# Turning the expert rows of a fused attention, mixture-of-experts and gated MLP kernel as fp32r instead of f32

## What was changed

The tile in SBUF that holds gathered rows, `xg` and `h_sb` gets a second name, `rest_r`, of type fp32r at the same bytes, and the identity gets an fp32r copy. The transposes of x (L502) and h (L539) of the expert stage read these names and write PSUM under an fp32r name. The first tile's x is turned as f32 as before, and in addition as fp32r into another PSUM bank; VectorE compares the two, and puts the result of the comparison into a gate weight; the second layer of the first tile waits for that. The transposes of attention and of the gated MLP are left as they were.

```diff
+        rest_r = raw.enter_context(nc.sbuf_tensor("rest_r", [P, REST], F32R))
         rest = sb("rest", [P, REST])
+        ident_r = sb("ident_r", [P, P], F32R)
...
+        xg_r = rest_r[:, at[0]:at[0] + D]
         xg = later(D)
+        h_r = rest_r[:, at[0]:at[0] + F]
         h_sb = later(F)
...
             def turn_x(t, first=False):
-                rows = xg
+                rows, eye, dst = xg_r, ident_r[:], ps_x[:].bitcast(F32R)
                 if first:
-                    rows = gath[0][:, 16:16 + D]
+                    rows, eye, dst = gath[0][:, 16:16 + D], ident, ps_x[:]
                     pe.wait_ge(g_in[0], 16)
+                    for c in range(DC):
+                        mm = pe.transpose(bank[2][:, c * P:(c + 1) * P].bitcast(F32R),
+                                          rest_r[:, 16 + c * P:16 + (c + 1) * P], ident_r[:])
+                    mm.then_inc(m_turned_r, 1)
...
                 for c in range(DC):
-                    mm = pe.transpose(ps_x[:, c * P:(c + 1) * P], rows[:, c * P:(c + 1) * P], ident)
+                    mm = pe.transpose(dst[:, c * P:(c + 1) * P], rows[:, c * P:(c + 1) * P], eye)
...
             def layer2(t, half, slot, first=False):
...
+                if half == 0 and first:
+                    pe.wait_ge(m_compared, 1)
...
             def turn_h(t, half, first=False):
...
                 for c in range(4):
-                    mm = pe.transpose(ps_ht[:, half, c * P:(c + 1) * P],
-                                      h_sb[:, (4 * half + c) * P:(4 * half + c + 1) * P], ident)
+                    mm = pe.transpose(ps_ht[:, half, c * P:(c + 1) * P].bitcast(F32R),
+                                      h_r[:, (4 * half + c) * P:(4 * half + c + 1) * P], ident_r[:])
...
+            link(nc.vector.tensor_copy(ident_r[:], ident))
...
             rest_x(0)
+            dve.wait_ge(m_turned_r, 1)
+            link(nc.vector.tensor_copy(y_sb, bank[2][:]))
+            link(nc.vector.tensor_tensor(y_sb, y_sb, bank[3][:], ALU.not_equal))
+            link(nc.vector.tensor_reduce(small[:, 11, 0:1], y_sb, AX.X, ALU.max))
+            link(nc.vector.scalar_tensor_tensor(out=gate_w[:, 0, 0:1], in0=small[:, 11, 0:1], scalar=1.0e6,
+                                                in1=gate_w[:, 0, 0:1], op0=ALU.mult, op1=ALU.add))
+            nc.vector.tensor_copy(small[:, 11, 1:2], small[:, 11, 0:1]).then_inc(m_compared, 1)
             expert_step(0, first=True)
```

More of the change, by code:

```diff
@@ L125, in build @@
         REST = GB * ROW + 4 * GN + GT * D + 2 * D
+        raw = ExitStack()
+        rest_r = raw.enter_context(nc.sbuf_tensor("rest_r", [P, REST], F32R))
+        raw.close()
         rest = sb("rest", [P, REST])
+        ident_r = sb("ident_r", [P, P], F32R)
         xin = sb("xin", [P, 2, DC, GN], F32R)
@@ L263, in build @@
         m_xturned = sem("m_xturned")
+        m_turned_r = sem("m_turned_r")
+        m_compared = sem("m_compared")
         m_xhi = sem("m_xhi")
```

## The computation

```python
def reference(**kwargs):
    attn_out = _attn_ref(...)                     # batch 4, heads 8, seq 576, head 64; window 32, half the heads dilated by 4
    x = attn_out.transpose(0, 2, 1, 3).reshape(B * S, H * D)          # 2304 x 512
    x = _moe_ref(x=x, ...)
    return _moe2_ref(x=x, ...)

def _moe_ref(x, w_gate, w_noise, noise, w1, w2):                      # E, F = 8, 1024
    noisy_logits = x @ w_gate + np.log1p(np.exp(x @ w_noise)) * noise
    top2 = np.argpartition(-noisy_logits, 2, axis=1)[:, :2]
    top2_w = ...                                                      # softmax of the two
    for e in range(E):
        for k in range(2):
            mask = top2[:, k] == e
            h = np.maximum(x[mask] @ w1[e], 0.0)
            out[mask] += top2_w[mask, k, None] * (h @ w2[e])
    return out

def _moe2_ref(x, w_gate, w_val, w_out):                               # 512 -> 1536 -> 512
    g = x @ w_gate
    return (g / (1.0 + np.exp(-g)) * (x @ w_val)) @ w_out
```

## Where the time went without the edit

| | before |
|---|---|
| time, median of 3 | 1184.28 us (1184.15 to 1184.87) |
| the profiled execution's own time | 1183.78 us |
| its span | 1182.0 us |
| PE busy (matmul) | 1127.5 us, 95% |
| PEld busy (weight load) | 994.6 us, 84% |
| DVE, ACT, POOL busy | 412.2, 293.3, 484.0 us |
| chain that ended last, PE's share | 91% |

### Profiler output for the unedited kernel

How to read it: one execution, slowest core, us unless ns; L and a number is a source line. 1 busy time by engine, 2 the same in 40 slices (tenths; PEclk the granted TensorE clock), 3 DMA queues, 4 the chain that set the end, 5 groups by cost and what they waited for, 6 DMA issues and landing times.

```text
span 1182.0 us, 19543 instructions
## 1 busy us (share of the span) xinstructions
PE 1127.5 (95%) x6316; PEld 994.6 (84%) x6317; DVE 412.2 (35%) x703; ACT 293.3 (25%) x675; POOL 484.0 (41%) x334
## 2 busy tenths in 40 slices
PE   7999439999999999999999999999999999999998
PEld 6999427888888888888888888999999999999997
DVE  6677452222222222222222234332332423323322
ACT  5777402111111121121111112221121221211211
POOL 5893054168975749392968328610010010100000
PEclk9999759999999999999999999999999999999999
DMA  8999338647642424242433322220020020200000
GB/s 254 298 314 278 67 108 271 205 157 258 197 133 81 141 79 134 71 150 66 141 122 124 98 80 80 89 61 21 1 80 0 10 70 0 80 0 0 27 1 27
DMA packets 62637, 129.26 MB, mean 109 GB/s; under 512 B 12784, under 2 KB 20976, under 8 KB 62608
## 3 DMA queue, kind: packets, MB, share of 16 engines
q0 software_dynamic: 18128, 64.42, 18.4%
q1 hardware_dynamic: 32240, 42.17, 10.9%
q10 hardware_dynamic: 12240, 22.29, 5.6%
HBM read 94.21 MB, written 34.64 MB: 109 GB/s over the span
## 4 chain that ended last, share of the span: by engine, by line
PE 91%; DMA 3%; SPq 2%; DVE 2%; issue 1%; ACT 1%; POOL 1%; ACTq 0%; DVEq 0%; POOLq 0%
PE bank L485 14%; PE bank L487 14%; PE bank L486 14%; PE bank L592 4%; PE bank L594 4%; PE bank L593 4%; PE wide L592 4%; PE wide L594 4%; PE wide L593 4%; PE wide L539 3%; PE wide L610 3%; PE wide L612 3%; PE wide L611 3%; PE bank L421 2%; PE wide L447 2%; PE bank L502 2%
## 5 line engine op out<-in xcount | busy, mean ns | idle before, releaser
L1012 POOL TENSOR_TENSOR wts<-stage,cfs 128x1024 fp32r<-128x1024 f32 x82 | 156.0, 1902 | 141.5 <-PE bank L487 132.1
L1014 POOL TENSOR_TENSOR wts<-stage,wts 128x1024 fp32r<-128x1024 f32 x82 | 196.8, 2400 | 6.4
L784 DVE TENSOR_TENSOR hid<-wide,hid 128x512 fp32r<-128x512 f32 x86 | 59.5, 692 | 266.9 <-ACT hid L916 266.9
L485 PE MATMUL bank<-wts,xin 128*128 x344 | 140.8, 409 | 2.9 <-DVE xin L778 2.9
L485 PE MATMUL bank<-wts,hid 128*128 x344 | 139.5, 406 | 0.4 <-issue 0.4
L916 ACT CAST hid<-wide 128x512 fp32r<-128x512 f32 x86 | 50.5, 587 | 348.9 <-PE wide L539 324.2
L487 PE MATMUL bank<-wts,xin 128*128 x344 | 136.9, 398 | 0.0
L486 PE MATMUL bank<-wts,xin 128*128 x344 | 136.8, 398 | 0.0
L487 PE MATMUL bank<-wts,hid 128*128 x344 | 135.8, 395 | 0.0
L486 PE MATMUL bank<-wts,hid 128*128 x344 | 135.8, 395 | 0.0
L1100 POOL DMA_INDIRECT rest<-ysort,posi x36 | 34.3, 953 | 247.7 <-PE bank L575 237.9
(11 more groups left out here) (125 smaller groups left out, 1925.8 us busy)
## 6 DMA issues: line engine op xcount, KB each, us to landing
stage<-wexp POOLq DMA_DIRECT2D x64, 512.0 KB, 4.1
xsort<-rest SPq DMA_DIRECT2D x43, 256.0 KB, 3.2
ysort<-rest ACTq DMA_DIRECT2D x43, 256.0 KB, 2.0
rest<-xsort ACTq DMA_DIRECT2D x42, 256.0 KB, 2.7
stage<-wffn POOLq DMA_DIRECT2D x18, 512.0 KB, 3.9
arena<-vt SPq DMA_DIRECT2D x24, 260.0 KB, 4.7
arena<-kt SPq DMA_DIRECT2D x24, 256.0 KB, 4.1
arena<-qt SPq DMA_DIRECT2D x48, 96.0 KB, 4.5
```

The costliest lines, as they stand in the source:

```text
L485: pe.matmul(dst, lhs[:, 0, c, :], w_hi_at, start=first, stop=False)
L784: nc.vector.tensor_tensor(hT[:, 1, cs, :], wide[0][:, half, :].rearrange("p (c i) -> p c i", c=4), hT[:, 0, cs, :].bitcast(F32), ALU.subtr ...
L1012: nc.gpsimd.tensor_tensor(hi, stage[u][:], cvec(K_ONE, 1).to_broadcast([P, CH]), ALU.mult).then_inc(w_hi, 1)
L1014: nc.gpsimd.tensor_tensor(lo, stage[u][:], hi.bitcast(F32), ALU.subtract).then_inc(w_lo, 1)
```

## Measured

The edit saved 0.72% of the run time.

| | before | after |
|---|---|---|
| time, median | 1184.57 us (4 runs, 1184.15 to 1186.27) | 1176.7 us (4 runs, 1175.84 to 1180.5) |
| ratio, 95% interval | | 0.9928 (0.9911 to 0.9946) |
| profiled execution's own time, span | 1183.78, 1182.0 us | 1180.5, 1178.7 us |

The kernel became 7.9 us faster, less than half of the 17 us that were forecast. The profiled execution is the slowest of the four after: the experts' first turning began at 170.61 us in it and at 166.35 us before. So stages are compared here, not the two spans.

The account below looks back on a forecast made before the run. The prediction took TensorE to bound the expert stage, so transpose savings count one for one. From 1184.3 us it took 18 us for cheaper transposes and added 0.7 us for the first tile: 1167 us, range 1156 to 1174 us.

Parts of the forecast that it names:

- the 17 us that were forecast: Whole kernel: 1184.3 us less 18 us for the transposes plus 0.7 us for added work, giving 1167 us.
- the place and the direction: Expert stage: TensorE sets the pace, so time saved on transposes counts one for one; faster by over 0.2%: 0.84.
- the price of an fp32r transpose: Expert-stage transposes of h and x: about 0.073 us each as fp32r against 0.108 us as f32, 0.035 us saved.
- 18 us were forecast: Expert stage: saving over 512 transposes at 0.035 us each; 26 us if they went at the wide matmuls' rate.
- The smaller term: First tile: four added transposes ahead of its f32 ones, up to 1 us, entered in the sum as 0.7 us.
- the comparison on VectorE is hidden: First tile: some 3 us of comparison on VectorE run while layer 1 occupies TensorE, so should add nothing.
- narrow fp32r would cost twice as much: Expert transposes: fp32r handled at twice today's cost adds 512 x 0.108 us, 1240 us; slower by over 0.2%: 0.09.
- the type would change nothing: Expert transposes: the type leaves the pace as it is, time stays at 1185 us; within 0.2%: 0.07.

## Review

### Why the prediction was wrong

Right were the place and the direction: TensorE alone sets the pace of the expert stage, the f32 transposes took 0.108 us each from it, and fp32r takes less.

What failed is the size of one term, the price of an fp32r transpose: "about 0.073 us each, 0.035 us saved". In the changed kernel eight transposes and what follows them take 0.70 us, about 0.087 us each, and only 0.021 us is saved. A tile took 12.490 us before (starts of a turning at 226.24 and 688.37 us, 37 tiles apart) and 12.270 us after (219.55 and 685.81 us, 38 apart): 0.22 us a tile, 9.2 us over 42 tiles, where 18 us were forecast.

The estimate took the matmuls of 512 columns for a guide, 0.058 us per 128 columns, and added a little for the weight block. But a transpose has 128 stationary columns for only 128 moving ones, and the loads do not hide behind so short a stream: they begin 0.08 to 0.09 us apart, where the f32 transposes, streaming for 0.11 us, hid theirs (f32 matmuls in attention start 0.109 us apart too, with 96 stationary columns and the same 128 moving ones). The main cause of the outcome is therefore that fp32r nearly halved the streaming, from 0.11 to 0.06 us, and the transposes ran into the weight load. With 64 stationary columns in three of four transposes, and the 128 moving columns left, the pace fell to 0.060 us, a tile to 12.03 us (starts at 215.82 and 672.84 us, 38 tiles apart) and the time to 1168.94 us; with 64 moving columns the loads stayed 0.08 to 0.09 us apart. The group also gains nothing at its end. From the start of its last transpose to that of the second product behind it 0.34 us passed before (301.94 to 302.28) and 0.39 us after (305.99 to 306.37): the first product's own load takes 0.11 us, as long as an f32 transpose streams and longer than an fp32r one does.

The Trainium skill's page "TensorE: Matmul & The Clock Gate", section "Back-to-back issue gap", gives about 81 ns for a sustained stream of loads and matmuls of 128 columns; the 0.083 to 0.087 us here agree. Its section "LDWEIGHTS (loading the stationary operand)" says that a load goes by columns and not by rows, which the loads of 64 rows (unchanged pace) and of 64 columns (shorter pace) bear out; an estimate by its formula, 128 / 1.2 = 107 ns for 128 columns, is what the fp32r product's load showed (0.11 us), but the fp32r transposes' loads were faster (0.083 to 0.087 us), and there the measurement decides.

The smaller term, 0.7 us for the added work of the first tile, was about the right size for what it priced: the additional turning costs 0.5 us (first turning to layer 1 of the first tile: 2.82 us before and with the added work left out, 3.33 us with it), and the comparison on VectorE is hidden, as predicted; it ended at 176.1 us, and VectorE's next input came only at 178.8 us. What the sum had no term for is the start of the second tile. Its layer 1 began at half the clock, 1.2 GHz, and its first seven matmuls took 3.04 us instead of 1.73, another 1.3 us. With turning and comparison left out a stretch at half the clock stayed, and the time was 1177.51 us. So it does not come from the comparison. The traces of the changed kernel and of all three variants of it show it within the first five matmuls of that layer, the one trace of the kernel before does not. TensorE had stood idle for 1.16 us before that layer in the kernel before and for 1.51 to 2.32 us in the others. Why it stood longer, and why the granted clock fell there, is left open.

The way to layer 1 of the second tile grew by 0.7 us in all (13.92 to 14.60), which matches the forecast by luck: 0.5 us more for the turning, 0.9 us less for layer 1 of the first tile, whose clock rose earlier (8.34 us before, 7.48 after), and 1.0 us more from there to the second tile, the longer idle time above all.

The parts add up: -9.2 for 42 tiles, +0.7 and +1.3 at the start, -0.55 in the MLP stage (467.37 to 466.82; nothing was changed there, and the other three runs had 466.99 to 467.62), together -7.75 us; the two traces differ by -7.55 us from the first turning on, and the medians by -7.9 us.

The rivals of the prediction, that narrow fp32r would cost twice as much or that the type would change nothing, fell: 1176.7 us lies clear of 1240 and of 1185 us.

### What to carry to other kernels

Price a small matmul by its slower side: here the pitch was the longer of streaming the moving columns (0.06 us as fp32r, 0.11 us as f32) and loading the stationary ones (0.08 to 0.09 us), and the pitch of wide matmuls tells only the first. When a cheaper type shortens the streaming of a group of 128 x 128 transposes, look at the distance between the starts of the weight loads; that is what is left, and the first product behind the group pays its own load. Going from 128 rows to 64 and back between neighbouring matmuls cost more here than the narrower operand could save.

### What the runs showed of the hardware

Transposes of 64 rows between matmuls of 128 rows opened gaps of 0.15 and 0.18 us at the two changes, where the pace is 0.08 to 0.09 us, and made the kernel 32 us slower than the changed one (1208.64 against 1176.7 us). The Trainium skill's page "TensorEngine Tiling (Array Packing)", section "Key Properties", says that a change of the tiling mode drains TensorE; the two gaps agree with it, if 64 rows are such a mode. Not every change of shape costs that: transposes of 64 stationary columns behind full ones kept a pace of 0.060 us, and in attention f32 transposes of 96 rows stand between matmuls of 128 rows without a gap (a change took 0.08 to 0.11 us from start to start, as between equals).

An f32 instruction, matmul or transpose, took 0.109 us of TensorE for 128 moving columns, with 96 stationary columns as with 128, and an fp32r transpose 0.060 us where its load was short enough.

The granted clock fell to half, 1.2 GHz, for about 3 us at the start of the second tile in four traces, with TensorE idle for 1.51 to 2.32 us just before, and did not in the one trace where it was idle for 1.16 us; in the changed kernel this cost 1.3 us. That the idle time is the cause is not shown.
